# Reordering two engines within a slot: the first product ahead of the transposes on TensorE, the exponential and the rectified product ahead of the high part on ScalarE

### What does this kernel compute?

```python
def _attn_ref(q, k, v, tau):
    scale = 1.0 / np.sqrt(q.shape[-1])
    scores = scale * np.matmul(q, k.transpose(0, 1, 3, 2))
    thresh = np.max(scores, axis=-1, keepdims=True) - tau
    scores = np.where(scores >= thresh, scores, -1000000000.0)
    scores = scores - np.max(scores, axis=-1, keepdims=True)
    attn = np.exp(scores)
    attn = attn / (np.sum(attn, axis=-1, keepdims=True) + 1e-09)
    return np.matmul(attn, v)

def _moe_ref(x, w_in, w_out):       # first layer
    h = x @ w_in
    r = np.maximum(h, 0.0)
    return (r * r) @ w_out

def _moe2_ref(x, w_in, w_out):      # second layer
    h = x @ w_in
    sp = np.where(h > 20.0, h, np.log1p(np.exp(np.minimum(h, 20.0))))
    return (h * np.tanh(sp)) @ w_out
```

### What does the change do?

On TensorE the first product of a slot's step comes ahead of the slot's transposes. On ScalarE the exponential of the slot's tile and the rectified product of the slot's step come ahead of the high part pt_hi. The instructions and their waits are the same.

```diff
@@ ScalarE, for s in range(SLOTS) @@
                     move_low_rows(c)
                 if 0 <= s - LAG < WHOLE_TILES:
                     whole_probs(s - LAG)
+                if s < TILES:
+                    exponential(s)
+                i = step_at(s)
+                if i is not None:
+                    rectify(i)
                 if WHOLE_TILES <= s - LAG < TILES:
                     high_probs(s - LAG)
-                if s < TILES:
-                    exponential(s)
                 if c is not None and c < WHOLE_CHUNKS:
                     copy_rows(c)
                 if s in KEYS_AT:
@@
                     high_values(VALUES_AT[s])
                 if s in WEIGHTS_AT:
                     high_weights(WEIGHTS_AT[s])
-                i = step_at(s)
                 if i is not None:
-                    rectify(i)
                     high_square(i)
@@ TensorE, for s in range(SLOTS) @@
-                if 0 <= s - LAG < TILES:
-                    transposes(s - LAG)
                 i = step_at(s)
                 if i is not None:
                     first_product(i)
+                if 0 <= s - LAG < TILES:
+                    transposes(s - LAG)
                 if second_step_at(s) is not None:
                     first_product2(second_step_at(s))
                 i = step_at(s - LAG2)
```

### What does the profiler show before the change?

How to read it: one execution, slowest core, us unless ns; L and a number is a source line. 1 busy time by engine, 2 the same in 40 slices (tenths; PEclk the granted TensorE clock), 3 DMA queues, 4 the chain that set the end, 5 groups by cost and what they waited for, 6 DMA issues and landing times.

```text
span 1143.8 us, 21010 instructions
## 1 busy us (share of the span) xinstructions
PE 1105.7 (97%) x7472; PEld 1040.4 (91%) x7472; DVE 760.4 (66%) x1977; ACT 644.6 (56%) x1230; POOL 585.1 (51%) x657
## 2 busy tenths in 40 slices
PE   5999899999999999999999999899999999999998
PEld 4777899999999999999999999898999999999997
DVE  5777677667677677776721014578787777878775
ACT  4877665656566565666533236555555555555554
POOL 4887887676866676667544445312222222222222
PEclk9999999999999999999999999999999999999999
DMA  4454322122212222121010204400101001010000
GB/s 135 131 147 119 104 62 70 51 65 70 59 53 58 60 55 74 48 66 54 20 51 15 88 2 148 153 24 1 56 1 56 1 1 56 1 56 1 28 1 28
DMA packets 72969, 64.81 MB, mean 57 GB/s; under 512 B 26016, under 2 KB 58272, under 8 KB 72864
## 3 DMA queue, kind: packets, MB, share of 16 engines
q1 hardware_dynamic: 67952, 58.45, 17.9%
q10 hardware_dynamic: 4912, 5.01, 1.3%
HBM read 49.28 MB, written 13.63 MB: 55 GB/s over the span
## 4 chain that ended last, share of the span: by engine, by line
PE 84%; DVE 6%; ACT 5%; issue 2%; POOL 1%; DMA 1%; SPq 0%; POOLq 0%; ACTq 0%; DVEq 0%
PE acc L131 8%; PE acc L132 8%; PE acc L133 8%; PE hidden L131 7%; PE hidden L133 7%; PE hidden L132 7%; PE pT L947 6%; PE outs L976 3%; PE outs L977 3%; PE pT L133 3%; PE scores L133 3%; PE pT L131 3%; PE scores L131 3%; PE scores L936 3%; PE pT L132 3%; PE scores L132 3%
## 5 line engine op out<-in xcount | busy, mean ns | idle before, releaser
L540 POOL TENSOR_TENSOR g_lo<-g,g_hi 128x384 fp32r<-128x384 f32 x96 | 97.9, 1019 | 309.4 <-ACT g_hi L571 309.4
L514 POOL TENSOR_SCALAR probs<-probs,inv_sum,flat 128x576 f32<-128x576 f32 x144 | 121.3, 843 | 125.4 <-DVE inv_sum L793 125.0
L131 PE MATMUL hidden<-x_hi,w_hi 128*128 128x256 f32 x576 | 170.6, 296 | 2.5 <-DVE x_lo L818 1.6
L131 PE MATMUL acc<-g_hi,w_hi 128*128 128x256 f32 x576 | 163.9, 285 | 0.2 <-POOL g_lo L535 0.2
L132 PE MATMUL acc<-g_lo,w_hi 128*128 128x256 f32 x576 | 162.9, 283 | 0.0
L133 PE MATMUL acc<-g_hi,w_lo 128*128 128x256 f32 x576 | 162.7, 283 | 0.0
L133 PE MATMUL hidden<-x_hi,w_lo 128*128 128x256 f32 x576 | 162.6, 282 | 0.0
L132 PE MATMUL hidden<-x_lo,w_hi 128*128 128x256 f32 x576 | 162.5, 282 | 0.0
L757 DVE TENSOR_SCALAR_CACHE_REDUCE s_neg<-scores 128x576 f32<-128x576 f32 x126 | 95.0, 754 | 72.1 <-PE scores L937 72.0
L530 POOL TENSOR_TENSOR rg<-rg 128x256 f32<-128x256 f32 x144 | 99.0, 687 | 79.4 <-ACT rg L645 78.5
L571 ACT ACTIVATE pt_hi<-pT 128x640 fp32r<-128x640 f32 x108 | 76.3, 706 | 68.9 <-PE pT L947 65.3
(11 more groups left out here) (116 smaller groups left out, 3103.3 us busy)
## 6 DMA issues: line engine op xcount, KB each, us to landing
k_raw<-kT SPq DMA_DIRECT2D x64, 144.0 KB, 2.9
q_raw<-qT SPq DMA_DIRECT2D x62, 144.0 KB, 3.0
y<-w_in SPq DMA_DIRECT2D x26, 256.0 KB, 2.7
y<-w_out SPq DMA_DIRECT2D x26, 256.0 KB, 3.1
x<-y ACTq DMA_DIRECT2D x9, 512.0 KB, 2.9
x_raw<-x SPq DMA_DIRECT2D x6, 768.0 KB, 4.8
out<-y SPq DMA_DIRECT2D x18, 256.0 KB, 2.3
v_raw<-v SPq DMA_DIRECT2D x32, 128.0 KB, 2.7
```

The costliest lines, as they stand in the source:

```text
L131: pe.matmul(out, a_hi, b_hi, start=first, stop=False, **flags)
L514: pool.tensor_scalar(probs[:, t, :], probs[:, t, :], inv_sum[:, t:t + 1], flat[:, t:t + 1], ALU.mult, ALU.add).then_inc(probs_ready, 1)
L540: pool.tensor_tensor(g2_lo[:, k % GRING, :], g2[:, k % 2, :], g2_hi[:, k % GRING, :].bitcast(F32), ALU.subtract).then_inc(g2_split, 1)
```

### How fast was the old version?

| | |
|---|---|
| time, median of 3 runs | 1145.21 us (1144.76 to 1146.25) |
| profiled execution | 1145.62 us, span 1143.8 us |
| TensorE (PE) busy | 1105.7 us, 97% |
| VectorE (DVE) busy | 760.4 us, 66% |
| ScalarE (ACT) busy | 644.6 us, 56% |
| GpSimd (POOL) busy | 585.1 us, 51% |
| granted TensorE clock | 0.997 |
| chain that ended last | PE 84%, DVE 6%, ACT 5%, issue 2% |

### What happened to the run time?

Slower: a run takes 0.64% more time than it did.

The changed kernel takes 1152.55 us (1150.51 to 1152.82), against 1144.99 us before (medians of four runs each): a ratio of 1.0064, 95% interval 1.0051 to 1.0077. It is slower, where 1139.3 us was forecast. The profiled execution took 1152.82 us, with a span of 1151.0 us beside 1143.8.

A forecast was written before the change was run, and what follows sets the result against it. TensorE was taken to bound the stretch from 119 to 583 us; -8.5 us for the waits ahead of the transposes and +2.5 us ahead of the weighing made -6, hence 1139.3 us, range 1134.5 to 1146.5.

The forecast's parts named there:

- The gain: Ahead of the transposes, 119 to 583 us, nearly all 14 waits for pt_lo go: about -8.5 us.
- The margin ahead of the weighing: Behind the transposes in weighing slots, 2.0 us of matmuls against 1.5 for pt_hi and pt_lo: 0.5 us left.
- The term: Ahead of the weighing, a late ScalarE or VectorE uses up the margin now and then: +2.5 us (2 to 3).
- The stated way to the slower side: VectorE starts pt_lo late in most weighing slots, 0.25 us each, half the gain gone: about 1150 us; slower 0.12.
- the 48 spoken of: About 48 slots in which TensorE weighs a chunk that needs pt_lo of the tile transposed in the same slot.
- The 0.6 us a case of the forecast: Ahead of the transposes, matmul starts 0.73 us apart where some 0.12 is the pitch: 0.6 us lost, 14 times.

The follow-up runs named there:

- another kernel with a wait of 2.83 us: The changed kernel with ScalarE's order rectified product, pt_hi, exponential instead of exponential, rectified product, pt_hi: 1151.83 us.

### Why was the prediction wrong?

The forecast was a gain of 6 us to 1139.3 us; the kernel became slower, 1152.55 against 1144.99 us. The main cause is that high and low part of the transposed probabilities (pt_hi on ScalarE, then pt_lo on VectorE), which TensorE needs later in the same slot to weigh a chunk of values, now come too late: TensorE waits 9.1 us in 14 waits ahead of the weighing, where it waited 0.3 us before, and counted between matmul starts that is 10.8 us more. Next come 3.2 us more of waits for the low part of x at the head of a block, 1.65 of them at the very first, and a wait of 2.2 us for g_lo, the low part of the squared product, in the first slots that hold both attention and first-layer work.

**The gain was sized rightly.** The forecast was that the waits for pt_lo ahead of the transposes go and bring 8.5 us, 0.6 for each of 14. They went entirely (6.1 us of booked waits before, none after). Between matmul starts they had cost 8.4 us, 0.60 us each for twelve of them.

**The margin ahead of the weighing was taken for chain length, and that is the step that failed.** The forecast set 2.0 us of matmuls behind the transposes against 1.5 us for pt_hi and pt_lo "in a row", and took 2 to 3 us for the 0.5 us margin being used up now and then. The 1.5 us hold only if both engines are free when their turn comes. They were not: ScalarE does its list in order, and the same change had put the exponential and the rectified product ahead of pt_hi. In one slot of the trace the transposes ended at 334.28 and pt_hi started at 335.35; pt_lo then ended at 336.90, 2.6 us after the transposes and not 1.5. The exponential was late in its turn, since VectorE came late to the row minimum that it needs, right after a split of x. The Trainium skill says, in PSUM — Partial Sum Buffer, section Engine vs sequencer instructions, that the queues of ScalarE, VectorE and GpSimdE are strict FIFO; the trace agrees, with a pt_hi whose input is 1.07 us old when it starts. The term was 2.5 us; measured it is 8.8 us of booked waits, 10.8 between matmul starts. The cause was shown by taking it away (the schedule repeats every 18 slots, so their length is a fine measure): with pt_hi ahead of the exponential the wait of 0.78 us in every 18 slots was gone; with the third of the four splits of x of a block also one slot earlier the one of 0.60 us went as well, the waits ahead of the weighing fell from 9.1 to 1.7 us, and 18 slots took 78.10 us instead of 79.09. How much of the late exponential is owed to the split of x is not shown: with that split one slot earlier and the exponential still ahead of pt_hi, the wait of 0.78 us stayed.

**A wait for x was left out of the sum.** A block's first product needs the low part of x, made in the slot before. The transposes used to stand ahead of it and covered 0.5 us: at one block's head the low part ended at 356.38 and the product, behind the transposes, started at 356.54. At the head of its slot the product waits: 4.8 us in 8 waits over the whole kernel, where it was 1.6 in 2.

**The start was left out as well.** In the first slots with both kinds of work the first product waits 1.65 us for the low part of x and the weighing 1.17 for pt_lo (both counted above), and the second product 2.20 for g_lo. With the new orders only behind the first four of these slots, the kernel took 1150.11 us, 2.4 less.

**ScalarE's part of the change was misjudged.** The forecast gave it no term, and the first theory after the result held it to be the culprit. With TensorE's new order and ScalarE's old one the kernel took 1200.72 us: the next first product, now at the head of its slot, waits for the rectified product, 38.3 us in 34 waits. With ScalarE's new order and TensorE's old one it took 1185.81 us. The two parts only work together. In ScalarE's part the exponential ahead of pt_hi makes the longer of the two repeated waits, yet pt_hi put back ahead of it saves only 0.29 us in 18 slots, and the kernel, at 1151.83 us, cannot be told from the changed one.

**The stated way to the slower side was right in kind.** It named VectorE's late start of pt_lo in the slots that weigh, at about 1150 us, with a chance of 0.12 for slower. It came in fewer slots than the 48 spoken of (14 waits), but with 0.65 us each instead of 0.25, and half of the gain did not have to go for it. The idea that the transposes can be moved without a new victim also fell: with both new orders only in slots that weigh nothing, the kernel took 1147.94 us, and the transposes of the following slot waited for pt_lo, 7.2 us in 14 waits.

**What the change could have brought.** Applied in both engines in one slot of nine, the one behind the slot without a second product, with the rectified product right behind the exponential in the others, the kernel took 1140.68 us, 0.4% less than before: the waits for pt_lo fall from 6.1 to 1.1 us and no new ones of weight arise. The 0.6 us a case of the forecast is not reached there: 18 slots take 77.40 us instead of 78.20, 0.40 for each case. The first product starts 0.24 us behind the last score matmul, 0.05 us after the rectified product ended, where matmuls in a row start 0.12 to 0.13 apart, and the next matmul follows 0.22 later.

What stays open: with both repeated waits gone the kernel still took 1151.0 us. Its 18 slots are only 0.10 us shorter than before the change, since a block's first product lost 0.55 us and two other slots 0.3 each; why those two lost it was not looked into. In its profiled execution the first slots with both kinds of work lost 2.2 us more than in the changed kernel. 0.7 of that is a longer wait for g_lo; 1.5 is a fall of TensorE's granted clock to 0.51 for 3.5 us, 1.4 us after a wait of 2.84. Why the wait for g_lo grew, and why the clock fell here but not in another kernel with a wait of 2.83 us, no run shows.

### What carries over to other kernels?

When work is moved behind other work on a saturated engine, list everybody who needs its result later and price each margin with the in-order lists of the helping engines as the new order leaves them, not with the sum of the bare durations; a chain of 1.5 us (pt_hi, then pt_lo) took 2.6 here. A stall that comes in one slot of nine is mended in that slot alone: here the change everywhere cost 0.6%, and in the one slot it gained 0.4%. Parts of a reordering on two engines may be ruinous one by one (+4.9% with TensorE's order alone and +3.6% with ScalarE's), so an engine's list must be read again for whom its tail now holds up.

### What did the runs show of the hardware?

A wait costs TensorE more than the idle time booked to it. The wait of 0.78 us ahead of the weighing lengthened its slot by 1.01 us, the one of 0.60 by 0.85, and the one of 0.29 for the low part of x by 0.45: about 0.2 us more each time. Booked idle time starts where the modelled end of the last matmul lies, 0.29 us after its start, while matmuls in a row start 0.12 to 0.13 apart.

TensorE's granted clock fell to its lower level (1.2 GHz) in slots with both kinds of work in the profiled executions of three kernels, each time during a wait of over 2 us or up to 1.4 us behind its end. With TensorE's order alone there were four falls, to 0.50 or 0.51 for 3.4 us each from 131.0, 349.4, 438.1 and 482.5 us, between 0.1 and 1.3 us after the end of a wait of 3.17 (the first) or 2.13 us; seven more waits of 2.13 or 2.22 us had no fall behind them. Such a fall costs 1.4 to 1.5 us here. It is booked as no wait, so a distance between slots that grows without one is worth a look at the granted clock. In the profiled executions of the kernels before and after there was none between 119 and 583 us.

The mask on VectorE took twice as long while GpSimd split a large tile. In the timeline of the kernel at 1140.68 us:

```profile
358.89 0.80 DVE L789 SCALAR_TENSOR_TENSOR probs<-s_neg,thresh,probs 128x576 f32<-128x576 f32 x1
...
361.07 1.44 POOL L499 TENSOR_TENSOR k_lo<-k_raw,k_hi 128x576 fp32r<-128x576 f32 x1
...
361.39 1.73 DVE L789 SCALAR_TENSOR_TENSOR probs<-s_neg,thresh,probs 128x576 f32<-128x576 f32 x1
```

The same instruction takes 0.80 us with GpSimd idle and 1.73 us when it starts in the middle of the split of keys. The Trainium skill says, in SBUF — State Buffer, section Who interferes with whom, that a VectorE instruction with two inputs in SBUF contends with a GpSimd instruction that reads SBUF; the two durations agree with it. So ScalarE's list, which GpSimd's splits wait for, may lengthen VectorE's list too: the mask took 909 ns on average between 119 and 583 us in the changed kernel and 1052 with pt_hi ahead of the exponential, which may be part of why that order won so little. That link was not tested by itself.
